# Expert 0's first 128 tokens computed as a tile of their own while the rest are routed

### Which function is being tuned?

```python
def _attn_ref(q, k, v):            # (4, 8, 576, 64) each
    ...
    return (out_up + out_local).astype(np.float32)

def _moe_ref(x, w_gate, w1, w2):   # N, D, E, F = 2304, 512, 8, 1024
    logits = x @ w_gate
    expert_idx = np.argmax(logits, axis=1)
    logits_shift = logits - logits.max(-1, keepdims=True)
    probs = np.exp(logits_shift)
    probs /= probs.sum(-1, keepdims=True) + 1e-09
    gate_w = probs[np.arange(N), expert_idx]
    out = np.zeros((N, D), dtype=np.float32)
    for e in range(E):
        mask = expert_idx == e
        if not mask.any():
            continue
        xe = x[mask]
        h = np.maximum(xe @ w1[e], 0.0)
        ye = h @ w2[e]
        out[mask] = gate_w[mask, None] * ye
    return out.astype(np.float32)

def _moe2_ref(x, w_in, w_out):     # 512 -> 2048 -> 512
    h = x @ w_in
    beta = 1.0
    neg = h <= -beta
    pos = h >= beta
    g = np.where(pos, h, np.where(neg, 0.0, (h + beta) ** 2 / (4.0 * beta)))
    return (g @ w_out).astype(np.float32)

def reference(**kwargs):
    ...
    attn_out = _attn_ref(**attn_kwargs)
    B, H, S, D = attn_out.shape
    x = np.ascontiguousarray(attn_out.transpose(0, 2, 1, 3)).reshape(B * S, H * D)
    x = _moe_ref(x=x, **moe_kwargs)
    return _moe2_ref(x=x, **moe2_kwargs)
```

### What was edited?

A tile of up to 128 tokens that chose expert 0 in batches 0 to 2 is put together during the last pairs of batch 3's attention: their ranks, their token numbers and a gather of their rows. TensorE then computes this tile with expert 0's weights after the last pair; the rank matmuls of the routing stand inside its first product (after three of its four steps) and the token-number matmuls inside its second (after four of its eight). The tokens are taken out of expert 0's one-hot table, so that the slots hold the others, and the tile is stored ahead of them in y_rows. ScalarE evacuates this tile, and its low parts come from a matmul by minus the identity that is accumulated into the same bank. The gate weights are gathered by a second gather of the same rows.

The logits of a batch are turned at the end of its last pair instead of in the last pair of all. The table of row numbers is built at the start. Expert 1's weights are loaded as soon as the staging buffers are free, instead of behind the tables, and VectorE computes two quarters of its low parts, GpSimd the other two. The `keep_clock` transposes are 16 instead of 36. The tables for the later experts' loads are computed behind the first slot.

```diff
...
-AMONG = ()
+EB = B - 1
+ET = EB * NT
+EH = DM // 2
+LEAST = (N - P) // P
+QUARTER = NCH // 4
...
+    XE = 4 * (4 * NT * 2 * D + 2 * NB * 2 * D)
+    at[0] = phase - 2 * NCH * CH * 4 + XE
+    early_x = sb("early_x", [P, XW])
...
+        def early_masks():
+            pool.wait_ge(early_placed, 2)
+            pool.tensor_copy(early_row[:], early_place[:]).then_inc(early_at, 1)
+            pool.tensor_tensor(early_id[:, 0, :], early[:], tile_f[:], ALU.mult).then_inc(early_at, 1)
+            pool.tensor_tensor(early_id[:, 1, :], early[:], row_id[:].to_broadcast([TQ, ET]), ALU.mult).then_inc(early_at, 1)
+
+        def early_gather():
+            pool.wait_ge(early_tok_done, 1)
+            pool.wait_ge(vd_step, N_PAIRS)
+            pool.wait_ge(gate_cleared, 16)
+            for j in range(PAIRS):
+                pool.wait_ge(x_stored[j], 16 * EB + 16)
+            pool.indirect_dma_start(early_x[:], None, x_nat[0:EB * S, :],
+                                    bass.IndirectOffsetOnAxis(ap=early_tok[:, 0:1], axis=0)).then_inc(early_loaded, 16)
...
-        pool.wait_ge(slot_tok_done, 1)
+        pool.wait_ge(first_lo, STG + NCH)
+        pool.sem_inc(lo_done, NCH)
         for j in range(PAIRS):
             pool.wait_ge(x_stored[j], 16 * B + 16)
         pool.wait_ge(gate_stored, 16)
+        pool.wait_ge(early_xT_full, 1)
+        pool.indirect_dma_start(early_x[:], None, x_nat, bass.IndirectOffsetOnAxis(ap=early_tok[:, 0:1], axis=0))\
+            .then_inc(early_gated, 16)
+        pool.wait_ge(slot_tok_done, 1)
...
-        for k in AMONG:
-            first_low(k, *REST[k])
-        pool.wait_ge(first_lo, STG + NCH)
-        pool.sem_inc(lo_done, NCH)
-        for n in range(NCH):
-            low_part(1, 1, n)
+        pool.wait_ge(lo_done, NCH + QUARTER)
+        for n in range(QUARTER):
+            low_part(1, 1, QUARTER + n)
             gather_slot(NOW + n)
-        for s in range(NOW + NCH, SLOTS):
+        for s in range(NOW + QUARTER, NOW + 2 * QUARTER):
+            gather_slot(s)
+        pool.wait_ge(lo_done, NCH + 3 * QUARTER)
+        pool.wait_ge(offsets_done, 1)
+        pool.wait_ge(early_gated, 16)
+        for n in range(QUARTER):
+            low_part(1, 1, 3 * QUARTER + n)
+            gather_slot(NOW + 2 * QUARTER + n)
+        for s in range(NOW + 3 * QUARTER, SLOTS):
...
+        act.wait_ge(early_xT_full, 1)
+        for half in range(2):
+            cols = slice(half * EH, (half + 1) * EH)
+            act.copy(xT[:, 0, cols], xT_ps[:, cols]).then_inc(early_x_hi, 1)
         for h in range(2):
             take_rows(B - 1, PAIRS - 1, h)
-
-
+        act.wait_ge(early_x_less, 1)
+        for half in range(2):
+            cols = slice(half * EH, (half + 1) * EH)
+            act.copy(xT[:, 1, cols], xT_ps[:, cols]).then_inc(early_x_lo, 1)
+        act.wait_ge(first_hi, NCH)
+        act.sem_inc(hi_done, NCH)
+        for n in range(STG):
+            load_chunk(1, 1, n)
         act.wait_ge(shifted_done, 1)
         act.activation(lexp[:], shifted[:], ACT.Exp).then_inc(lexp_done, 1)
-        act.wait_ge(first_hi, NCH)
-        act.sem_inc(hi_done, NCH)
+
+        for half in range(2):
+            act.wait_ge(early_h_full, half + 1)
+            act.activation(hs[:, half * CH:(half + 1) * CH], h_ps[half][:], ACT.Relu).then_inc(early_relu, 1)
+        for half in range(2):
+            act.wait_ge(early_hT_full, half + 1)
+            act.copy(hT[:, 0, half * CH:(half + 1) * CH], hT_ps[half][:]).then_inc(early_hT_hi, 1)
+        for half in range(2):
+            act.wait_ge(early_hT_less, half + 1)
+            act.copy(hT[:, 1, half * CH:(half + 1) * CH], hT_ps[half][:]).then_inc(early_hT_lo, 1)
+        for n in range(STG):
+            high_part(1, 1, n)
+        for n in range(STG, STG + AHEAD):
+            load_chunk(1, 1, n)
+        for n in range(STG, NCH):
+            if n == XE // (4 * CH):
+                act.wait_ge(early_stored, 16)
+            next_high(1, 1, 1, n)
 
 
         act.wait_ge(tables_done, 1)
@@ -834,7 +948,6 @@
         def expert_weights(c, par):
             load_weights(c, par, act.value_load(load_exp[0:1, bass.ds(c, 1)], min_val=0, max_val=E - 1))
 
-        expert_weights(1, 1)
...
+        def early_first():
+            dve.wait_ge(lg_done, EB + 1)
+            dve.tensor_reduce(lmax[:, 0:ET], lg[:, 0:ET, :], AX, ALU.max).then_inc(early_step, 1)
+            dve.wait_ge(early_step, 1)
+            dve.tensor_tensor(early0[:], lg[:, 0:ET, 0], lmax[:, 0:ET], ALU.is_equal).then_inc(early0_done, 1)
+
+        def early_rank():
+            dve.wait_ge(early_ranked, 1)
+            dve.tensor_tensor_scan(early_upto[:], seg[:, 0:ET], tp[1][0:TQ, ET:2 * ET], 0.0, ALU.mult, ALU.add).then_inc(early_step, 1)
+            dve.wait_ge(early_step, 2)
+            dve.tensor_tensor(early_place[:], early_upto[:], tp[1][0:TQ, 0:ET], ALU.add).then_inc(early_placed, 1)
+            dve.wait_ge(early_placed, 1)
+            dve.scalar_tensor_tensor(early[:], early_place[:], float(P), early0[:], ALU.is_lt, ALU.mult).then_inc(early_placed, 1)
+
+        def early_rows():
+            dve.wait_ge(row_numbers_done, 1)
+            dve.wait_ge(early_at, 1)
+            dve.tensor_tensor(at_row[:, :, 0:ET], row_number[:, :, 0:ET], early_row[:].unsqueeze(1).to_broadcast([TQ, P, ET]),
+                              ALU.is_equal).then_inc(early_at, 1)
+
+        def early_take_tokens():
+            dve.wait_ge(early_tokens, 1)
+            dve.tensor_scalar(early_tok96[:], pool_sc[:, 0:1], float(TQ), None, ALU.mult).then_inc(early_step, 1)
+            dve.wait_ge(early_step, 3)
+            dve.tensor_tensor(early_tok[:], early_tok96[:], pool_sc[:, 1:2], ALU.add).then_inc(early_tok_done, 1)
...
+            if ends:
+                take_batch(b)
+            if tail and i == 1:
+                early_rank()
+            if tail and i == 2:
+                early_rows()
...
+        then(dve.tensor_tensor(onehot[:].rearrange("p e t -> p t e"), ties1[:], per_tile(tmax), ALU.is_equal))
+        dve.wait_ge(early_placed, 2)
+        dve.tensor_tensor(onehot[:, 0, 0:ET], onehot[:, 0, 0:ET], early[:], ALU.subtract).then_inc(onehot_done, 1)
...
+        def low_near(lo):
+            dve.wait_ge(lo_done, NCH + lo)
+            for n in range(lo, lo + QUARTER):
+                cols = slice(n * CH, (n + 1) * CH)
+                dve.wait_ge(hi_done, NCH + n + 1)
+                dve.tensor_tensor(wts[:, 1, 1, cols], stage[:, n % STG, :], wts[:, 1, 0, cols], ALU.subtract).then_inc(lo_done, 1)
+
+        def early_take_y():
+            dve.wait_ge(early_y_full, 1)
+            dve.wait_ge(early_gated, 16)
+            dve.tensor_scalar(early_x[:, 0:DM], y_ps[:], early_x[:, GATE:GATE + 1], None, ALU.mult).then_inc(y_evac, 1)
...
+        early_take_y()
         split_x(0)
+        low_near(0)
         relu(0)
         split_x(1)
         split_h(0)
...
+        def early_ranks():
+            pe.wait_ge(tables_const, 19)
+            pe.wait_ge(rows_evac, 2 * (4 * EB + 1) + 2)
+            pe.wait_ge(early0_done, 1)
+            pe.matmul(tp[1][0:TQ, 0:ET], before_f[:], early0[:], start=True, stop=True)
+            pe.matmul(tp[1][0:TQ, ET:2 * ET], ones_f[:], early0[:], start=True, stop=True).then_inc(early_ranked, 1)
+
+        def early_token_ids():
+            pe.wait_ge(pexp_done, PC * N_PAIRS)
+            pe.wait_ge(early_at, 4)
+            for t in range(ET):
+                e = pe.matmul(pool_sc[:, 0:2], at_row[:, :, t], early_id[:, :, t], start=(t == 0), stop=(t == ET - 1))
+            e.then_inc(early_tokens, 1)
+
+        def early_turn_x():
+            pe.wait_ge(early_loaded, 16)
+            for k in range(KD):
+                e = pe.matmul(xT_ps[:, k * P:(k + 1) * P], early_x[:, k * P:(k + 1) * P], ident[:], start=(k == 0), stop=(k == KD - 1),
+                              is_transpose=True)
+            e.then_inc(early_xT_full, 1)
+
+        def early_less_x():
+            pe.wait_ge(minus_done, 1)
+            pe.wait_ge(early_x_hi, 2)
+            pe.matmul(xT_ps[:], minus[:], xT[:, 0, :], start=False, stop=True, skip_group_check=True).then_inc(early_x_less, 1)
...
             for h in range(2):
+                if last and h == 0:
+                    early_turn_x()
                 if last and h == 1:
-                    pe.wait_ge(lg_done, 1)
                     turn_logits(B - 1)
+                    early_less_x()
...
-        pe.wait_ge(tables_const, 14)
-        pe.wait_ge(onehot_done, 1)
-        oh = onehot[:].rearrange("p e t -> p (e t)")
-        pe.matmul(sc[1][0:TQ, 0:E * TT], before_b[:], oh, start=True, stop=True)
-        pe.matmul(sc[1][0:TQ, E * TT:2 * E * TT], ones_b[:], oh, start=True, stop=True).then_inc(ranks_full, 1)
-        pe.wait_ge(at_done, 3)
-        for t in range(TT):
-            if t == TT // 2:
-                pe.wait_ge(at_done, 4)
```

(146 more changed lines are left out.)

112 lines of the change are left out of this document (67 added, 45 removed).

### Where does the old version spend its time?

One profiled execution on the slowest core, in us unless ns is written; L12 is line 12 of the kernel. 1 busy time (PEld: TensorE's weight loads), 2 busy tenths in 40 slices (PEclk: granted clock), 3 DMA queues, 4 the chain that ended last, 5 costly groups with the idle time before them and its releaser, 6 DMA issues.

```text
span 842.9 us, 17516 instructions
## 1 busy us (share of the span) xinstructions
PE 809.7 (96%) x5514; PEld 702.4 (83%) x5515; DVE 412.0 (49%) x765; ACT 303.0 (36%) x661; POOL 454.5 (54%) x481
## 2 busy tenths in 40 slices
PE   5999997699999999999999999999999999999997
PEld 5888885578888888788789899989989998999995
DVE  4898997654555565555352332333333242333231
ACT  4677674022433223422233233223323223223222
POOL 6999996398887657856555214214223223222322
PEclk9999998699999999999999999999999999999999
DMA  7889983476775456644351002002002000100000
GB/s 173 223 194 231 229 211 98 117 218 215 221 213 163 146 149 204 202 138 152 131 156 34 1 1 76 1 0 76 1 1 75 0 0 37 38 0 3 35 1 38
DMA packets 108455, 88.51 MB, mean 105 GB/s; under 512 B 66368, under 2 KB 80192, under 8 KB 108416
## 3 DMA queue, kind: packets, MB, share of 16 engines
q10 hardware_dynamic: 23040, 41.95, 16.5%
q1 hardware_dynamic: 81936, 34.67, 15.8%
q0 software_dynamic: 3440, 11.38, 4.1%
HBM read 72.87 MB, written 15.10 MB: 104 GB/s over the span
## 4 chain that ended last, share of the span: by engine, by line
PE 90%; DVE 5%; issue 2%; ACT 1%; POOL 0%; DMA 0%; SPq 0%; POOLq 0%; DVEq 0%; ACTq 0%
PE tp L1400 13%; PE tp L1402 12%; PE tp L1401 12%; PE pt L1402 5%; PE pt L1401 5%; PE pt L1400 5%; PE xo L1400 5%; PE xo L1402 5%; PE xo L1401 5%; PE sc L1401 3%; PE sc L1402 3%; PE sc L1400 3%; PE pt L1444 2%; PE sc L1217 2%; PE xo L1279 1%
## 5 line engine op out<-in xcount | busy, mean ns | idle before, releaser
L648 POOL TENSOR_TENSOR act_s<-act_f,act_s 128x384 fp32r<-128x384 f32 x96 | 97.4, 1017 | 279.2 <-ACT act_s L859 279.1
L525 POOL TENSOR_TENSOR wts<-stage,wts 128x512 fp32r<-128x512 f32 x144 | 184.8, 1306 | 65.2 <-ACT wts L736 63.9
L736 ACT CAST wts<-stage 128x512 fp32r<-128x512 f32 x144 | 88.8, 621 | 196.1 <-DMA stage<-in_moe_w 91.7
L857 ACT ACTIVATE clamped<-clamped,mhalf 128x384 f32<-128x384 f32 x96 | 59.2, 617 | 199.4 <-DVE clamped L1163 199.4
L1400 PE MATMUL tp<-x2T,wts 128*128 128x384 f32 x384 | 130.7, 340 | 0.0
L1402 PE MATMUL tp<-x2T,wts 128*128 128x384 f32 x384 | 128.8, 336 | 0.0
L1401 PE MATMUL tp<-x2T,wts 128*128 128x384 f32 x384 | 128.7, 335 | 0.0
L1163 DVE TENSOR_SCALAR clamped<-tp 128x384 f32<-128x384 f32 x96 | 53.5, 557 | 149.4 <-PE tp L1402 149.4
L1167 DVE SCALAR_TENSOR_TENSOR act_f<-tp,clamped 128x384 f32<-128x384 f32 x96 | 53.5, 558 | 66.3 <-ACT clamped L857 66.3
L1402 PE MATMUL pt<-wts,act_s 128*128 128x512 f32 x192 | 75.3, 392 | 0.0
L1401 PE MATMUL pt<-wts,act_s 128*128 128x512 f32 x192 | 75.1, 391 | 0.0
(11 more groups left out here) (207 smaller groups left out, 1471.3 us busy)
## 6 DMA issues: line engine op xcount, KB each, us to landing
stage<-in_moe_w ACTq DMA_DIRECT2D x128, 256.0 KB, 3.1
y_rows<-xg SPq DMA_DIRECT2D x21, 260.0 KB, 3.3
x<-y_rows SPq DMA_DIRECT2D x6, 780.0 KB, 4.4
qn<-in_q SPq DMA_DIRECT2D x32, 144.0 KB, 4.2
kn<-in_k SPq DMA_DIRECT2D x32, 144.0 KB, 4.4
v<-in_v SPq DMA_DIRECT2D x16, 288.0 KB
x_nat<-xb SPq DMA_DIRECT2D x16, 288.0 KB, 3.5
stage<-in_moe_w_in ACTq DMA_DIRECT2D x16, 256.0 KB, 2.8
```

The lines of the kernel that those rows point to most:

```text
L525: pool.tensor_tensor(wts[:, par, 1, cols], stage[:, n % STG, :], wts[:, par, 0, cols], ALU.subtract).then_inc(lo_done, 1)
L648: pool.tensor_tensor(act_s[f % 4][:, 1, :], act_f[f % 4][:], act_s[f % 4][:, 0, :], ALU.subtract).then_inc(act_lo, 1)
L736: act.copy(wts[:, par, 0, n * CH:(n + 1) * CH], stage[:, n % STG, :]).then_inc(hi_done, 1)
L857: act.activation(clamped[f % 2][:], clamped[f % 2][:], ACT.Square, bias=mhalf[:], scale=0.5).then_inc(square_done, 1)
```

### What were the times without the change?

| | before |
|---|---|
| median of 3 runs | 845.08 us (843.95 to 846.61) |
| profiled execution | 844.84 us, span 842.9 us |
| PE / DVE / ACT / POOL busy | 96% / 49% / 36% / 54% |
| granted TensorE clock, 140 to 145 us | 0.66 |
| granted TensorE clock, 145 to 160 us | 0.50 |
| granted TensorE clock, 160 to 165 us | 0.80 |
| granted TensorE clock, 165 to 260 us | 1.00 |
| PE busy in 145 to 150 us and in 150 to 155 us | 0.53 and 0.68 us of 5 |
| stores of slots (y_rows<-xg) | 21 |

### Did it help?

Change in run time: +0.55%.

| | before | after |
|---|---|---|
| median of 6 runs | 844.52 us (843.07 to 846.61) | 849.24 us (848.81 to 849.75) |
| profiled execution | 844.84 us, span 842.9 us | 848.95 us, span 846.7 us |
| ratio after to before, 95% interval | | 1.0055 (1.0045 to 1.0066) |
| stores of slots | 21 | 20, and one of the early tile |
| TensorE clock granted, 149 to 164 us | 0.56 | 1.00 |

The change makes the kernel 4.7 us slower, where 6.8 us faster had been forecast (from the 845.1 us of the first three runs before). The interval of the ratio excludes 1, but the loss is small: 0.55%.

What follows compares the result with a forecast made beforehand. TensorE was taken to bound the slots, and the routing chain the stretch between attention and the slots, where TensorE mostly waits. Sum: 845.1 - 12.3 + 6.5 - 1 = 838.3 us, range 833 to 843.5 us.

Steps and rivals of the forecast that it cites:

- One slot less, -12.3 us: Slot loop: the early tile takes 128 tokens of expert 0, so 20 slots stay of 21, 12.3 us less.
- The delay of the first slot, +6.5 us: Ahead of the first slot: later logits, rank matmuls and token numbers delay its product by about 6.5 us, to near 171.
- About 1 us back between the first two slots: Between the first two slots: eight keep-clock transposes go, which returns about 1 us.
- No cost of expert 1's weights on two engines: Switch to expert 1: its weights are split earlier and by two engines, so the earlier switch should cost nothing.
- The clock: Early tile: TensorE stays at half clock, the first slot starts 15 us later instead of 6.5, and the time is 848 us.
- Expert 0's number of slots: Slot loop before the change: expert 0 holds four slots, as expert 2's weights could be cast only at 203.4 us.

### Why was the prediction wrong?

The forecast was 838.3 us, 6.8 us faster than before; measured were 849.24 us, 4.7 us slower than 844.52.

**The main cause: a 0.43 us copy stands behind 9.6 us of other work on VectorE, at the moment when TensorE has nothing else to do.** TensorE turns each slot's rows before it multiplies them, and from the third slot on it turns a copy that VectorE makes. The change moves the tables for later experts' loads from ahead of the first slot to behind it, and adds four low parts of expert 1's weights behind them. They occupy VectorE from 180.5 to 190.1 us. TensorE was through with the second slot's first product at 184.7 us and waited 7.0 us for the copy of the third slot's rows (start at 191.07 us). With this copy alone moved ahead of the block, all the same work staying, the kernel took 844.0 us instead of 849.2 (ratios to the kernel before 0.9999 and 1.0055, with intervals that do not touch), and the turn of these rows started at 185.1 us instead of 191.6.

Step by step:

- *One slot less, -12.3 us.* Right: 20 stores of slots instead of 21, at 12.27 us from slot to slot.
- *The delay of the first slot, +6.5 us.* Right in size: its product starts at 170.12 us against 164.16 before, +5.96. The early tile does fill the gap. The last logits came 3.7 us later where 3 had been estimated. The rank matmuls then came another 2.6 us late, where 3 had been forecast from a clock near half; but the granted clock was 1.00 from 149 to 164 us, and the 2.6 us have another origin: the tile's first matmul starts only 1.7 us behind the last logits, and its 18 matmuls take 4.2 us at full clock. That this term came out is in part luck. The token numbers came 0.4 us late (0.6 forecast), and 0.7 us came back between them and the first slot.
- *About 1 us back between the first two slots.* It did not come: from the first slot's product to the second's it took 8.93 us before and 8.84 after. Where eight identity transposes stood, TensorE now waits 1.6 us for VectorE's split of the second slot's rows.
- *No cost of expert 1's weights on two engines.* This is the step that failed. The prediction looked at whether the weights would be there in time, and they were. It did not ask what VectorE would have to leave waiting while it made them, and it had no term for the tables that now stand behind the first slot. From the first slot's product to the third slot's turn the kernel before took 14.65 us and the changed one 21.51: +6.86. The slot behind the wait took another 4.2 us more.
- *The clock.* The prediction feared half clock in the early tile. It came in another place: in the 7 us wait the granted clock fell to 0.50 (1.2 GHz) and stayed there until 199 us, and the next slot took 16.4 to 16.5 us instead of 12.3. With identity transposes in the wait the clock stayed at 1.00 and this interval was 2.6 us shorter; the other 1.5 us stayed, and they follow any such wait (the product behind the turn starts 1.85 us behind it instead of 0.36). The whole kernel took 848.4 us with the transposes, only 0.9 us less, within the uncertainty.
- *Expert 0's number of slots.* The prediction took four of them from ScalarE's first cast of expert 2's weights at 203.39 us, right behind the end of the fourth slot's first product. The trace after contradicts this reading. The cast at the same place in ScalarE's order overwrites expert 0's weights too, and it is made before the third slot's first product has begun (that runs from 202.4 to 208 us), so expert 0 has at most two slots left and had at most three:

```profile
201.74 0.62 ACT L824 CAST wts<-stage 128x512 fp32r<-128x512 f32 x1 [4.03 <-DMA stage<-in_moe_w]
```

  The two instants before had only coincided. The error did not touch the term of 12.3 us, but it hid how soon expert 2's weights are wanted: in the fifth slot after the change, in the sixth before it.

**The second limit, which the first one hid, is GpSimd's queue.** GpSimd begins expert 2's low parts at 212.3 us, behind seven gathers of 1.25 us each; before the change it was 210.1 us. The slots come a slot sooner, this queue does not. With the copy alone moved, TensorE waited for three of these low parts in the fifth slot's first product; this interval took 14.2 us and the next 13.8 us (with the late product that follows any such wait), and the kernel ended level with the kernel before (ratio 0.9999, 0.9988 to 1.0011). With the copy moved and the seven gathers put behind expert 2's low parts, they began at 202.4 us, the two intervals were 12.3 and 12.7 us, and the kernel took 841.0 us, faster than before (ratio 0.9967). With the gathers moved alone and VectorE's block left, it took 849.8 us: no gain. So the order is shown: VectorE's block first, GpSimd's queue behind it.

The two halves of VectorE's block cannot be mended by removing one. With the tables ahead of the first slot it took 850.4 us: VectorE then stood 3.3 us idle in front of its low parts, for GpSimd's quarter before them, and TensorE still waited 4.9 us for the copy. With the low parts back on GpSimd it took 852.4 us: the wait fell only to 4.9 us, and expert 2's low parts began 4.7 us later still.

What stays open: even the best order tried, 841.0 us, is 2.7 us above the forecast. In that order the interval behind the third slot's turn is still 15.5 us instead of 12.3, with 1.5 us of it waiting for relu behind the same block. That relu's place was not tried. Why the product behind a wait starts 1.5 us late is not shown, and what the low clock costs the whole kernel is known only as at most about 3 us.

### What carries over to other kernels?

Work that fills one engine's gap has a price in the order of the others: for each block moved, look up the next instruction behind it in the same engine's order, who waits for it, and when that engine runs dry. A short copy that feeds the critical engine belongs ahead of long work that has slack. And when the critical engine is made to arrive a slot earlier, every queue that feeds it (here the gathers and weight parts on GpSimd) must arrive earlier too; else the gain ends at the first operand that still comes at its old time.

### What did the runs show of the hardware?

Small VectorE operations stretched where they met a GpSimd operation on two SBUF tiles. In the changed kernel the operation on 1x64 elements (tab_e) took 1.61 us and a cast of 8 elements 1.60 us; GpSimd's low parts ran from 180.72 for 1.30 us and from 183.15 for 1.31 us, and both stretched operations ended within 0.1 us of one of them. With the tables ahead of the first slot, where GpSimd only issued gathers, the same two took 0.20 and 0.16 us. This adds about 2.9 us to the tables in the place to which the change moved them. Larger copies stretched too: the copy of a slot's rows (128x512) took 0.43 us as a rule, and 3.06 us once, from 216.82 us on, in the run with the low parts on GpSimd, beside four low parts that began at 217.04 us.

The Trainium skill, "SBUF — State Buffer", section "Who interferes with whom", says that a VectorE instruction with two SBUF inputs contends with a GpSimd instruction that reads SBUF, and that the issue order decides which of the two is blocked. The trace agrees that they contend: tab_e took 1.61 us against 0.20 and ended with the low part. The order it does not bear out: tab_e is recorded as starting at 180.50 us, 0.22 us ahead of the low part, and was the one held. The same section lists the cast among the operations that can take the shared ports when their operands meet certain conditions; here one took 1.60 us against 0.16, and in the run with the copy alone moved, where it started behind the end of a low part, 0.16 us.

TensorE's granted clock was 1.00 from 150 to 165 us in the changed kernel, through waits of up to 0.3 us, and fell between 188 and 189 us, in the wait that began at 184.7 us. Before the change it was 0.50 from 145 to 160 us, with TensorE busy 6.0 of the 16 us from 144 to 160. At the same place it is not the same in every execution: in the run with the copy moved, which does the same work up to there, it was 0.55 from 145 to 150 and 0.76 from 150 to 155 us, against 0.72 and 1.00.
